# A routed expert kernel: GpSimd's gather waits for the fourth low part of the step's first product

## The edit

One wait is added to GpSimd's part of an expert step, ahead of the gather. `htl_ready` is raised once for each low part, four times a step.

```diff
             def step(t, r, s, more):
                 if more:
+                    pool.wait_ge(htl_ready, 4 * t + 4)
                     gather(t + 2, r)
                 scatter(t, r)
                 if more:
```

## The computation

```python
logits = x @ w_gate + modality_bias[modality_id]
e_idx = np.argmax(logits, axis=1)
...
gate_w = probs[np.arange(N), e_idx]
out = np.zeros((N, D), dtype=np.float32)          # N = 4608, D = 512
for e in range(E):                                # E = 8
    mask = e_idx == e
    if not mask.any():
        continue
    h = np.maximum(x[mask] @ w1[e], 0.0)          # 512 -> 1024
    out[mask] = gate_w[mask, None] * (h @ w2[e])  # 1024 -> 512
```

## Where the time went without the edit

| | |
|---|---|
| time, median of 3 runs | 1159.28 us (1158.12 to 1161.23) |
| span of the profiled execution | 1294.5 us |
| TensorE busy (matmul) | 1192.0 us, 92% of the span |
| VectorE, ScalarE, GpSimd busy | 674.9, 399.4, 555.3 us |
| mean granted TensorE clock | 0.953 of full |
| 200 to 400 us: TensorE busy, clock | 198.64 of 200 us, 1.00 |
| 820 to 1000 us: TensorE busy, clock | 155.30 of 180 us, 0.91 |
| 1000 to 1200 us: TensorE busy, clock | 171.40 of 200 us, 0.91 |

### One profiled run, no edit

One profiled execution on the slowest core, in us unless ns is written; L12 is line 12 of the kernel. 1 busy time (PEld: TensorE's weight loads), 2 busy tenths in 40 slices (PEclk: granted clock), 3 DMA queues, 4 the chain that ended last, 5 costly groups with the idle time before them and its releaser, 6 DMA issues.

```text
span 1294.5 us, 29767 instructions
## 1 busy us (share of the span) xinstructions
PE 1192.0 (92%) x11982; PEld 1098.4 (85%) x11983; DVE 674.9 (52%) x1260; ACT 399.4 (31%) x906; POOL 555.3 (43%) x565
## 2 busy tenths in 40 slices
PE   9989999999999999999999978897888898878887
PEld 7879999999999999999999966677777787767776
DVE  1998988988987665344545822223222432233222
ACT  1666555556555333332323301111111311111111
POOL 2446767766774555000001064443333354433333
PEclk9999999999999999999999987889889898898898
DMA  9836536437443343443446224110111011110011
GB/s 351 298 102 183 150 111 197 131 116 208 111 139 94 103 115 114 135 143 127 134 136 225 66 74 163 41 35 32 32 34 39 24 42 39 35 32 32 32 41 41
DMA packets 103779, 137.88 MB, mean 107 GB/s; under 512 B 20083, under 2 KB 70003, under 8 KB 103668
## 3 DMA queue, kind: packets, MB, share of 16 engines
q1 hardware_dynamic: 41060, 79.51, 19.4%
q10 hardware_dynamic: 53040, 36.29, 9.6%
q0 software_dynamic: 9568, 20.51, 4.9%
HBM read 93.58 MB, written 43.21 MB: 106 GB/s over the span
## 4 chain that ended last, share of the span: by engine, by line
PE 46%; another core or an unknown queue 10%; issue 3%; DVE 1%; ACT 1%; POOL 0%; DMA 0%; ACTq 0%; POOLq 0%; DVEq 0%
PE rt L787 6%; PE rt L788 6%; PE rt L789 6%; PE x2p L787 5%; PE ab L789 5%; PE x2p L789 5%; PE x2p L788 5%; PE ab L788 5%; PE ab L787 5%; DVE htl L1980 1%; ACT hth L1406 1%; PE ab L943 0%; DMA out<-y_out,tok_c 0%; DVE gl L1545 0%
## 5 line engine op out<-in xcount | busy, mean ns | idle before, releaser
L1980 DVE SCALAR_TENSOR_TENSOR htl<-ab,hth 128x512 fp32r<-128x512 f32 x76 | 52.3, 691 | 292.2 <-ACT hth L1406 222.7
L788 PE MATMUL ab<-xtl,e1h 128*128 128x256 f32 x608 | 171.6, 282 | 4.3 <-issue 4.3
L789 PE MATMUL ab<-xth,e1l 128*128 128x256 f32 x608 | 170.2, 280 | 4.2 <-issue 4.2
L787 PE MATMUL ab<-xth,e1h 128*128 128x256 f32 x608 | 170.5, 280 | 3.0 <-issue 2.8
L1406 ACT ACTIVATE hth<-ab 128x512 fp32r<-128x512 f32 x76 | 45.3, 598 | 414.3 <-PE ab L789 229.8
L752 POOL DMA_INDIRECT xq<-x_rows,idx_q x152 | 145.1, 955 | 55.9 <-issue 42.9
L763 POOL DMA_INDIRECT out<-y_out,tok_c x38 | 38.5, 1014 | 243.6 <-DVE y_out L2001 240.0
L787 PE MATMUL x2p<-e2h,hth 128*128 128x512 f32 x152 | 70.7, 465 | 64.1 <-DVE htl L1980 59.2
L787 PEld LDWEIGHTS ab<-xth,e1h 128*128 128x128 f32 x608 | 114.8, 189 | 5.6 <-issue 4.9
L788 PEld LDWEIGHTS ab<-xtl,e1h 128*128 128x128 f32 x608 | 115.1, 189 | 5.2 <-issue 4.5
L789 PEld LDWEIGHTS ab<-xth,e1l 128*128 128x128 f32 x608 | 115.0, 189 | 3.3 <-issue 3.3
(11 more groups left out here) (236 smaller groups left out, 3528.3 us busy)
## 6 DMA issues: line engine op xcount, KB each, us to landing
gr<-g_rows SPq DMA_DIRECT2D x36, 512.0 KB, 3.5
kv<-in_v SPq DMA_DIRECT2D x24, 512.0 KB, 4.7
qt<-in_q ACTq DMA_DIRECT2D x38, 256.0 KB, 4.3
kv<-in_k SPq DMA_DIRECT2D x16, 576.0 KB, 5.3
g_rows<-gst ACTq DMA_DIRECT2D x72, 128.0 KB, 2.8
g_rows<-gst ACTq DMA_DIRECT2D x36, 256.0 KB, 3.2
x_rows<-xr SPq DMA_DIRECT2D x36, 256.0 KB, 2.2
stage<-in_moe_w SPq DMA_DIRECT2D x8, 1024.0 KB
```

The costliest lines, as they stand in the source:

```text
L787: pe.matmul(outp, lh, rh, start=first, stop=False)
L788: pe.matmul(outp, lh, rl, start=False, stop=False)
L789: return pe.matmul(outp, ll, rh, start=False, stop=last)
L1980: dve.scalar_tensor_tensor(out=htl[:, fs, :].rearrange("p f n -> p (f n)"), in0=ab[n // 2][:, n % 2, :], scalar=0.0, in1=hth[:, fs, :].rea ...
```

## Timing with the edit

The edit hardly moved the run time (+0.39%).

The kernel with the wait takes 1162.78 us (median of 6 runs, 1162.45 to 1164.92), the kernel before 1159.14 us (6 runs beside it, 1157.49 to 1161.23). The ratio is 1.0039, 95% interval 1.0027 to 1.0050. The two medians lie 3.6 us apart; the ratio makes the loss 4.5 us, and its interval 3.1 to 5.8 us.

A forecast was written before the change was run, and what follows sets the result against it. TensorE was taken to bound the expert steps at 22.2 us, with about nothing changed in the loop. The tail added 4.3 us: 1159.3 + 4.3 = 1163.6 us, predicted as 1163.5 us, range 1122 to 1171 us.

The forecast's parts named there:

- The steps are bound by TensorE at about 22.2 us: In each expert step TensorE sets the pace: first product 11.2 us, second product 11.0 us, 22.2 us together.
- the stall in the profile before: Fourth high part 9.3 us late, losing 6.2 us per step, about 118 us over 19; mostly the profiled execution's own.
- The way to the other side: Stall partly in timed runs; freeing 2 us in 18 steps, less 4.3 us, gives about 1128 us; faster: 0.36.
- GpSimd keeps up in the loop, and the rows land in time: In the loop, gather 13.4 us plus scatters 2.6 us fit 22 us steps; rows land some 5 us early.
- The tail grows by 4.3 us: In the last step the unused gather precedes both scatters, done 17.4 us after the first product against 13.1 us.

## Afterwards

### Why the prediction was right

The main cause: the wait makes the last step's gather, whose rows nobody uses, begin at the end of the first product, and GpSimd issues it ahead of the last two scatters. In the traces the last scatter then starts 6.94 us after VectorE began to weigh the second half of the result, where it was 1.65 us without the wait. With the wait in the last step alone the kernel took 1162.91 us (ratio 1.0040, 1.0027 to 1.0054), with the wait in every step but the last 1158.47 us (1.0005, 0.9996 to 1.0014), against 1162.78 us with all of them (1.0039); the kernel before took 1159.1 us beside the last of these and 1158.0 us beside the first two.

- *The steps are bound by TensorE at about 22.2 us, and the stall in the profile before is the profiled execution's own.* Right. That profile showed 28.4 us from one step's fourth high part (the last of four pieces that ScalarE makes of the first product) to the next step's; a second profile of the same kernel showed 22.14 us and a span of 1155.6 us, and the profile after the change 22.15 us, with TensorE busy 180.00 of 180 us in both. The forecast took this from the gap between the span (1294.5 us) and the median of the runs (1159.28 us), which about 6.2 us in 19 steps nearly fills. One row was misread on the way: the 9.3 us by which the fourth part was called late are the idle time of ScalarE before it, of which 2.2 us are there in the undisturbed profiles too, so it was some 7 us late; the sum did not use the figure. The way to the other side, that the stall was partly in the timed runs too and the change would free it, to about 1128 us, fell with it.
- *GpSimd keeps up in the loop, and the rows land in time.* Right, though the room is not the same in every step. In the profile after the change, the step that begins its gather at 1075.75 us has issued the last of the row transfers by 1086.66 us, landing took 2.4 us in the median, and the transposes that read the rows begin at 1096.94 us, so some 8 us are left, where about 5 us were forecast. In the one step of that trace in which a new expert's weights are split beside the gather, the issues took longer (958.85 us for the last, transposes at 964.05 us), and only about 3 us were left.
- *The tail grows by 4.3 us.* Right in mechanism and direction; the term was somewhat small by the traces. The second scatter was to be done 17.4 us after the first product with the wait and 13.1 us without; it was done 18.9 us (1139.97 to 1158.85) and 13.6 us (1139.39 to 1152.98) after it, 5.3 us apart. The gather's issue was to end 15.1 us after the first product; it ended 16.2 us after it (1139.97 to 1156.20 us). The sum had left out the 1.0 us between the fourth low part (ready at 1141.32 us) and GpSimd's first cast (1142.34 us), of which the chain of waits puts some 0.6 us to GpSimd's sequencer at the line that loads a register; and one transfer took 1.47 us where 0.94 was usual. The two scatters took 2.65 us from there, where 2.3 us were put in. At the last instruction 4.9 us of the 5.3 were left, because the scatter landed faster (2.64 against 3.06 us; the first profile of the kernel before has 2.64 us too, so this need not come from the change). The timed runs put the loss at 4.5 us by their ratio, and the interval, 3.1 to 5.8 us, holds both 4.3 and 4.9 us.

That the time fell into the range says little: it ran from 1122 to 1171 us, with room for a gain of 37 us, and a faster kernel was given a chance of 0.36. What the runs bear out is the mechanism and the size of its sum. That 1163.5 us lies within 1 us of 1162.78 us is partly luck, since both ends of the tail were put too short, by 1.5 and 0.5 us, and the errors partly cancelled.

Of the scatter itself, its row of 1.01 us is not the end: the Trainium skill, "Perfetto Trace Analysis", section "DMA Instruction — SWDGE (GPSIMD)", says that the profile ends such an instruction when the descriptors are written, not when the data have moved. The trace agrees: in the chain of waits the last scatter counts 2.64 us from its start to its landing.

### What to carry to other kernels

A wait that is free in every turn of a loop can still cost in the last one, where no later work covers it: work out the last turn by itself, in the order in which each engine takes its instructions. Here an engine that was not the bottleneck set the end, because it had a prefetch nobody needed ahead of the final stores. (Whether the wait would be free with the last prefetch left out altogether was not run.) And before a stall in a profile is put into the sum, lay the span beside the timed runs: where the span is far longer and the stall fills the gap, take a second profile.

### What the runs showed of the hardware that was not expected

A profiled execution of a kernel can run far longer than the others without any change in its code. The first profile of the kernel before spans 1294.5 us, against 1155.6 us in its second profile, and in most steps its fourth high part came some 6 to 8 us late, about 2.1 us after GpSimd's last gather issue. TensorE itself was not late. Rows of that first profile, from TensorE and ScalarE:

```profile
1067.52 0.28 PE L789 MATMUL ab<-xth,e1l 128*128 128x256 f32 x1
1067.64 0.40 PE L787 MATMUL x2p<-e2h,hth 128*128 128x512 f32 x1
...
1075.71 0.60 ACT L1406 ACTIVATE hth<-ab 128x512 fp32r<-128x512 f32 x1 [10.09 <-remote]
...
1077.09 0.80 PE L787 MATMUL x2p<-e2h,hth 128*128 128x512 f32 x1 [5.20 <-DVE htl L1980]
```

The first product's last matmul begins at 1067.52 us and TensorE goes on with the second product, but ScalarE takes up the fourth part only at 1075.71 us, and TensorE, which needs the low part made from it, stands for 5.20 us until 1077.09 us. Behind this stand the granted clock fell too, to a mean of 0.58 of full from 1076 to 1082 us, near the lower of its two levels (1.2 of 2.4 GHz). What held ScalarE up is not known: none of the four later profiles shows it, though the second profile of the kernel before issues its gathers at the same point of the step.

The moved gather also met VectorE's subtractions. Where an expert's weights are split beside it, the timelines of VectorE and GpSimd after the change show:

```profile
947.42 4.49 DVE L1826 TENSOR_TENSOR e1l<-stage,e1h 128x2048 fp32r<-128x2048 f32 x2 [1.11 <-ACT e1h L1379]
947.86 2.67 POOL L752 DMA_INDIRECT xq<-x_rows,idx_q  x1 [0.31 <-issue]
950.83 1.90 POOL L752 DMA_INDIRECT xq<-x_rows,idx_q  x1 [0.30 <-issue]
```

Two issues that take 0.94 us elsewhere took 2.67 and 1.90 us beside two subtractions of 128x2048; beside the next two subtractions two more took 2.35 and 1.90 us, and with the wait left out in the last step alone the same four took 2.68, 1.89, 2.35 and 1.90 us. In the second profile of the kernel before the gather is over when these subtractions begin, and there no transfer of rows takes over 1.28 us. The step had the room for it, so the time did not move. The Trainium skill, "SBUF — State Buffer", section "Who interferes with whom", says that a `tensor_tensor` with both inputs in SBUF contends with GpSimd's reads, and infers that it does not hold up descriptor generation. Here the issues beside it were longer; whether the port did it was not tried.
